# Filler products and new shares of expert work around a banded-attention plus two-layer expert kernel's searches, and weight requests split in two

## What was changed

Three things are edited. (1) `keep_busy` issues 128x128 products of the identity into `HB[0]`, whose results nobody reads: in search 0 three or six behind each round's count and more behind the later steps, and in search 1 six behind each of the first two rounds. (2) `room` gives other shares: search 1 nothing in its first two rounds and then 6 units a round, every later search 8 units ahead of its rounds and 9 in each. (3) SyncE requests W1 of the second layer once the last `layer1` on its buffer is done (`h_mm`, `h2_mm`), and W2, as before, once that tile's `layer2` is (`y_mm`, `y2_mm`).

```diff
+            def load_w1(e, par):
+                sp.dma_start(W1[:, par, :]...).then_inc(s[f"w_in{par}"], 16)
+
+            def load_w2(e, par):
+                sp.dma_start(W2[:, par, :]...).then_inc(s[f"w2_in{par}"], 16)
+
             sp.wait_ge(s["teA_ready"], 1)
             for k in range(KA):
+                e = sp.value_load(teA_i[0:1, k:k + 1], min_val=0, max_val=E - 1)
+                if k < 2:
+                    sp.wait_ge(s["h_mm"], FC * (E - 1 + k))
+                else:
+                    sp.wait_ge(s["h2_mm"], 2 * (k - 1))
+                load_w1(e, k % 2)
                 if k < 2:
                     sp.wait_ge(s["y_mm"], CT * (E - 1 + k))
                 else:
                     sp.wait_ge(s["y2_mm"], START + k - 1)
-                e = sp.value_load(teA_i[0:1, k:k + 1], min_val=0, max_val=E - 1)
-                load_weights(w1b, w2b, e, k % 2)
+                load_w2(e, k % 2)
             for e in range(2):
+                sp.wait_ge(s["h2_mm"], 2 * (KA - 1 + e))
+                load_w1(e, e)
                 sp.wait_ge(s["y2_mm"], START + KA - 1 + e)
-                load_weights(w1b, w2b, e, e)
+                load_w2(e, e)
...
             for n in range(2, E):
                 with sp.If(n < loaded):
                     last = sp.value_load(list_i[0:1, 1, n - 2:n - 1], min_val=0, max_val=NSLOT)
+                    e = sp.value_load(list_i[0:1, 0, n:n + 1], min_val=0, max_val=E - 1)
+                    wait(sp, "h2_mm", 2 * KA + 2 * last)
+                    load_w1(e, n % 2)
                     wait(sp, "y2_mm", START + KA + last)
-                    e = sp.value_load(list_i[0:1, 0, n:n + 1], min_val=0, max_val=E - 1)
-                    load_weights(w1b, w2b, e, n % 2)
+                    load_w2(e, n % 2)
...
             def room(w):
                 if w == 1:
-                    rounds = [0, 6] + [4] * 5 + [9] * (ROUNDS - 7)
-                elif w < 4:
-                    rounds = [4, 7 if w == 2 else 4] + [9] * (ROUNDS - 2)
-                else:
-                    rounds = [9] * ROUNDS
-                return [0 if w == 1 else 4] + rounds + [15, 28, 4, 6 if w < 5 else 12]
+                    return [0] + [0, 0, 6] + [6] * (ROUNDS - 3) + [15, 28, 4, 8]
+                return [8] + [9] * ROUNDS + [15, 28, 4, 6 if w < 5 else 8]
...
+            def keep_busy(w, count):
+                if w == 0:
+                    for _ in range(count):
+                        mm(HB[0][:, 0:128], ident[:, :], ident[:, :], start=True, stop=True)
...
                 for n in range(ROUNDS):
...
+                    keep_busy(w, 3 if n < NT // 2 else 6)
+                    if w == 1 and n < 2:
+                        keep_busy(0, 6)
                     work(q[1 + n])
                 pe.wait_ge(s["tau_diag"], w + 1)
                 mm(TAU, ones8[:, :], diag[:, :], start=True, stop=True).then_inc(s["tau_mm"], 1)
+                keep_busy(w, 14)
                 work(q[ROUNDS + 1])
                 pe.wait_ge(s["rows_ready"], w + 1)
                 mm(BAS, tri[:, :], rowt[:, :], start=True, stop=True)
                 mm(BASN, ones_bf[:, :], rowt[:, :], start=True, stop=True).then_inc(s["base_mm"], 1)
+                keep_busy(w, 22)
                 work(q[ROUNDS + 2])
                 fold(w)
                 work(q[ROUNDS + 3])
+                keep_busy(w, 2)
                 ids(w)
+                keep_busy(w, 5)
                 work(q[ROUNDS + 4])
```

More of the change, by code:

```diff
@@ L395, in _ @@
                     load_closed(2 * i + par + 2, par)
+            def load_w1(e, par):
+                sp.dma_start(W1[:, par, :].rearrange("p (c f) -> p c f", c=KC),
+                             w1b[bass.ds(e, 1), :, :].rearrange("o (c p) f -> p (o c) f", p=128)).then_inc(s[f"w_in{par}"], 16)
+            def load_w2(e, par):
+                sp.dma_start(W2[:, par, :].rearrange("p (c f) -> p c f", c=FC),
+                             w2b[bass.ds(e, 1), :, :].rearrange("o (c p) f -> p (o c) f", p=128)).then_inc(s[f"w2_in{par}"], 16)
             sp.wait_ge(s["teA_ready"], 1)
             for k in range(KA):
+                e = sp.value_load(teA_i[0:1, k:k + 1], min_val=0, max_val=E - 1)
[4 more added lines that the diff above has]
+                load_w1(e, k % 2)
                 if k < 2:
```

## What the kernel has to compute

```python
# first expert layer: N, D, E, F = 3072, 512, 8, 1024
cap = N // E
logits = x @ w_gate
for idx in np.argsort(-logits.flatten()):
    tok, e = idx // E, idx % E
    if assigned[tok] >= 0 or counts[e] >= cap:
        continue
    assigned[tok] = e
    counts[e] += 1
for e in range(E):
    mask = assigned == e
    out[mask] = np.maximum(x[mask] @ w1[e], 0.0) @ w2[e]
# second expert layer, on out
do_compute = x @ w_skip > 0
e_idx = np.argmax(xc @ w_gate, axis=1)
for e in range(E):
    mask = e_idx == e
    y[mask] = gate_w[mask, None] * (np.maximum(xc[mask] @ w1[e], 0.0) @ w2[e])
out[do_compute] = xc + y
```

## Baseline

| what | value |
| --- | --- |
| time, median of 3 runs | 942.91 us (942.81 to 944.79) |
| profiled execution: its time, its span | 941.44 us, 939.7 us |
| TensorE matmul busy | 851.5 us (91% of the span) |
| VectorE busy | 469.6 us (50%) |
| ScalarE busy, GpSimd busy | 227.7 us, 220.0 us |
| mean granted TensorE clock | 0.965 of full speed |

### One profiled run, no edit

The page is one execution under the profiler, slowest core; times in us unless marked ns, Lnnn a source line. Parts: engine busy times, 40 slices in busy tenths (PEclk is TensorE's granted clock), DMA queues, the critical chain, the costliest instruction groups (busy, mean ns, idle before and its releaser), DMA issues.

```text
span 939.7 us, 14076 instructions
## 1 busy us (share of the span) xinstructions
PE 851.5 (91%) x4242; PEld 500.6 (53%) x4243; DVE 469.6 (50%) x2130; ACT 227.7 (24%) x698; POOL 220.0 (23%) x321
## 2 busy tenths in 40 slices
PE   5899998626999899999999999999999999999992
PEld 4789887413545364645545464645544444444441
DVE  8689885776676767767666662521910000000000
ACT  4466664401121120212121121202111112111120
POOL 4678873001030202021020202020021111112120
PEclk8899999956999999999999999999999999999996
DMA  7978741533160706152432507345887855115110
GB/s 211 277 215 239 208 144 25 218 140 123 40 241 0 257 23 234 45 204 77 157 123 74 183 23 257 134 157 202 296 297 280 313 214 205 40 33 204 33 34 3
DMA packets 58291, 145.36 MB, mean 155 GB/s; under 512 B 5840, under 2 KB 10448, under 8 KB 58240
## 3 DMA queue, kind: packets, MB, share of 16 engines
q1 hardware_dynamic: 43624, 114.63, 35.5%
q0 software_dynamic: 6960, 21.69, 7.1%
q10 hardware_dynamic: 7656, 8.36, 2.7%
HBM read 119.83 MB, written 23.59 MB: 153 GB/s over the span
## 4 chain that ended last, share of the span: by engine, by line
PE 75%; DVE 11%; DMA 7%; issue 3%; POOL 2%; SPq 0%; DVEq 0%; ACT 0%; POOLq 0%
PE bank L1307 18%; PE bank L1321 14%; PE bank L1440 11%; PE bank L1418 11%; DMA W<-in_moe_w 5%; PE bank L1188 3%; DVE junk L908 3%; PE bank L1210 3%; PE bank L1197 2%; PE bank L1465 2%; PE bank L1224 2%; PE bank L1375 2%; PE bank L1429 1%; DMA vw<-vs 1%; PE bank L1296 1%
## 5 line engine op out<-in xcount | busy, mean ns | idle before, releaser
L1321 PE MATMUL bank<-W,hT 128*128 128x512 f32 x384 | 180.7, 603 | 0.0
L1307 PE MATMUL bank<-xgT,W 128*128 128x384 f32 x512 | 180.1, 498 | 0.6 <-ACT xgT L677 0.6
L908 DVE TENSOR_SCALAR_CACHE_REDUCE junk<-Vt,cand 128x192 bf16<-128x192 f32 x376 | 136.1, 409 | 4.8
L1418 PE MATMUL bank<-W,x2T 128*128 (+1 forms) x288 | 127.1, 593 | 2.9 <-SPq L409 1.4
L1440 PE MATMUL bank<-W,h2T 128*128 (+1 forms) x288 | 127.9, 597 | 0.2
L1064 DVE SCALAR_TENSOR_TENSOR o<-bank,gate,x 128x512 f32<-128x512 f32 x18 | 13.5, 750 | 228.9 <-PE bank L1440 228.8
L1307 PEld LDWEIGHTS bank<-xgT,W 128*128 128x128 f32 x512 | 91.2, 192 | 54.2 <-issue 3.4
L1321 PEld LDWEIGHTS bank<-W,hT 128*128 128x128 f32 x384 | 66.7, 191 | 55.4 <-issue 52.6
L1418 PEld LDWEIGHTS bank<-W,x2T 128*128 128x128 f32 x288 | 54.2, 190 | 71.4 <-issue 71.4
L1440 PEld LDWEIGHTS bank<-W,h2T 128*128 128x128 f32 x288 | 53.2, 190 | 63.9 <-issue 63.4
L748 ACT ACTIVATE h<-bank 128x512 f32<-128x512 f32 x36 | 21.5, 597 | 221.4 <-PE bank L1418 221.4
(11 more groups left out here) (275 smaller groups left out, 1062.3 us busy)
## 6 DMA issues: line engine op xcount, KB each, us to landing
W<-in_moe_w SPq DMA_DIRECT2D x38, 2048.0 KB, 7.7
vw<-in_vwin SPq DMA_DIRECT2D x16, 576.0 KB
qc<-in_qT SPq DMA_DIRECT2D x16, 384.0 KB, 6.7
kc<-in_kT SPq DMA_DIRECT2D x16, 384.0 KB, 7.5
vb<-in_vblk SPq DMA_DIRECT2D x16, 384.0 KB, 6.6
x_rows<-xr SPq DMA_DIRECT2D x24, 256.0 KB, 2.1
y_rows<-yb ACTq DMA_DIRECT2D x24, 256.0 KB
vw<-vs ACTq DMA_DIRECT2D x14, 144.0 KB
```

What stands on the lines that cost most here:

```text
L908: ins = ve.tensor_scalar(junk[:, c, :], Vt[:, :], cand[:, c:c + 1].bitcast(fp32), 0.0, ALU.is_ge, ALU.add, accum_out=cnt[:, c:c + 1])
L1307: ins = mm(HB[r % 2][:, 0:CAP], w1[:, c, 128 * r:128 * r + 128], xgT[:, c, :], start=(c == 0), stop=(c == KC - 1))
L1321: ins = mm(YB[j % 2][:, :], hT[:, r, 128 * j:128 * j + 128], w2[:, r, :], start=(r == 0), stop=(r == FC - 1))
L1418: ins = mm(HB2[h][:, :], x2T[par][:, c, :], W1[:, bass.ds(wb, 1), c * F + 512 * h:c * F + 512 * h + 512].rearrange("p o f -> p (o f)"), st ...
```

## Expected

TensorE was taken as the limit nearly everywhere from the second search on, VectorE's chain in the first. Terms 0.5 + 4.5 + 2.8 = 7.8 us took 942.9 to 935.1 us, stated as 935.5 us, range 931.5 to 940.

## On the chip

The edit saved 0.65% of the run time.

| what | before | after |
| --- | --- | --- |
| time, median of 20 runs each | 943.33 us | 937.77 us |
| range of the runs | 940.62 to 953.44 us | 933.98 to 945.17 us |
| ratio after to before, 95% interval | | 0.9935 (0.9913 to 0.9957) |
| profiled execution: its time, its span | 941.44 us, 939.7 us | 938.46 us, 936.7 us |
| TensorE matmul busy | 851.5 us | 875.2 us, filler products included |

The change is 6.1 us faster by the ratio, with an interval of 4 to 8 us. The sign and the range of the prediction held; its sum of 7.8 us was larger than the gain, and one of its terms had the wrong sign.

The account below looks back on a forecast made before the run.

Parts of the forecast that it names:

- TensorE is the limit from the second search on: Searches 1 onward: TensorE limits nearly everywhere, so filled idle time and its clock move the end; search 0 hangs on VectorE's chain.
- 4.5 were predicted: Searches 2 and 3 and what follows: eight units ahead and full rounds fill most idle TensorE time, about 4.5 us gained.
- The weight term: Second layer: the two weight waits of 1.44 and 1.36 us end, 2.8 us gained.
- W1 7 us earlier: Second layer: W1 requested 7 us earlier, W2 no earlier, so each half has the rate to itself.
- the term for the opening: Searches 0 and 1: fillers, faster first products and smaller shares, less the repayment of 26 units, gain 0.5 us.
- the fillers' cost: First rounds of search 0: three more fillers behind transposes at the low clock cost about 1 us.
- the gain in search 0: End of search 0: fillers raise the clock but give the chain only about 1 us, its own products being short.
- search 1 itself: Search 1: ends some 6 us earlier with 26 units less in its rounds, 5.8 us to be made up.
- The way to a slower kernel that the prediction named: Searches 0 and 1: unrepaid units, low clock and delayed counts lose about 10 us against 7 gained, 946 us; slower 0.03.
- Its third part: Search 1: its smaller shares leave 26 units unrepaid, within the about 10 us lost.

## Looking back

### Why the prediction was right, and where a step of it was wrong

The time fell from 943.33 to 937.77 us (ratio 0.9935, 0.9913 to 0.9957), and the prediction had 935.5 us in a range of 931.5 to 940. Stages are compared here from the first search's transposes of V to the last products, 749.6 us before and 743.7 us after, since the attention ahead of them varies by some us from run to run. A search opens with its transposes of V, and a unit is the measure of expert work in the list, 0.22 us of TensorE each.

**The main cause is idle TensorE time taken away in two places.** The new shares of expert work give 4.0 us: without fillers but with shares and weight requests that stretch takes 742.2 us, and with the weight requests alone 746.1 us. The earlier W1 requests give 3.4 us: alone they bring it from 749.6 to 746.1 us, and were timed at a ratio of 0.9951 (0.9932 to 0.9969). The fillers give nothing net (2.3 us lost in search 0, 2.2 us won in search 1). In the profiled run after, a scatter that landed late cost 1.4 us besides, and whether that belongs to the fillers is open (below). 4.0 + 3.4 + 0 - 1.4 is 6.0 us, against the 5.9 measured. By timed medians the kernel without any fillers was further below the one before than the changed kernel is (ratio 0.9893, 0.9847 to 0.9939, from four runs), but the two intervals overlap.

**The mechanism "TensorE is the limit from the second search on" held from search 2 on, but not in search 1.** The openings of searches 2 and 3 had 1.5 and 2.6 us idle and have none after the change. From the opening of search 2 to the second layer both kernels take 372 us, the changed one with 24 units more, which are 5.3 us at 0.22 us each. So 4.9 us of idle time went, where 4.5 were predicted. That has the late scatter in it: the kernel without fillers, which did the same 24 units more, took 371.2 us, so 6.3 us went there and the term was too small. In search 1 TensorE still stood idle for 7.6 of 48.3 us after the change (8.3 of 53.2 before).

**The weight term held: 2.8 us predicted, 3.7 measured.** Two tiles waited 1.44 and 1.36 us for an expert's weights; afterwards none waits. The distances of the tiles shrank by 1.6 and 1.5 us at these two and by 0.6 us in all at three tiles between and behind them. These tiles wait for a signal that SyncE gives once both halves have landed. In the kernel before that was 15.8 and 14.7 us behind the request for W2, which went out 0.4 to 0.5 us behind that for W1. In the kernel after W1 went out 10.6 and 3.0 us ahead of W2, and W2 landed 10.0 and 12.6 us behind its own request. The prediction had W1 7 us earlier; the second request came less early, as SyncE waits for one expert's halves before it requests the next. That the wait doesn't move to W2 was shown by the run with this part alone: its tiles follow each other in 15.33 us.

**The step that failed is the term for the opening: a gain of 0.5 us was predicted, a loss of 2.7 us measured** (search 0 2.3 us longer, search 1 4.9 us shorter, 5.3 us of units put off). Three sizes in it were off.

First, the fillers' cost. The prediction set about 1 us in the first rounds, from the length of transposes at the low clock. Two rounds took 5.73 us with fillers and 3.83 without, so 1.9 us. A filler is a full fp32 product and goes in two instructions: fourteen of them fill 3.39 us at the full clock, 0.24 us each, while eight transposes of the same shape take 1.04 us, 0.13 each. The page "TensorE: Matmul & The Clock Gate" of the Trainium skill, under Terms, says that on trn2 weight loads and matmuls have a transpose mode that is four times faster for FP32. The rows here agree in direction, but the factor is about two.

Second, the gain in search 0. About 1 us was predicted for its chain at the higher clock. Behind the last round the chain did get shorter, 13.08 instead of 13.59 us from the products of the threshold to the next opening. But the six fillers behind each of the last two counts held up what follows: from the last count but one to the products of the threshold it is 3.00 us instead of 2.28. Without any fillers search 0 took 46.30 us, and with the late ones alone, at a mean clock of 0.93 instead of 0.74, 46.46 us. The gain of the clock lies where TensorE has long work: 1.2 us in the transposes of the gathered rows and 1.4 us in the first products of search 1.

Third, search 1 itself. It was to end some 6 us earlier and ended 4.9 us earlier, and without any fillers only 2.7 us (50.47 instead of 53.16 us), for 5.3 us of units put off. A round with nine units took 2.05 us from count to count before, and one with six takes 1.91 us now and leaves TensorE idle for 0.33 us of it. So such rounds go at the pace of VectorE's chain, and a unit taken out of them does not shorten them by its 0.22 us. The prediction took TensorE for the limit there too.

**The way to a slower kernel that the prediction named was in part real.** It said that fillers could delay counts in search 0, and they did, by 1.9 us in the first rounds and 0.7 in the last. It said that the low clock could stay through search 1's first products, and it didn't (1.00 over the whole of search 1). Its third part, that the smaller shares of search 1 are not paid back, was false for the change as it stands, and for a reason that the prediction didn't have. It treated the units put off in search 1 as a price, paid back by filling the later openings. They are also what allows that filling. The next expert's rows can be transposed only when their gather has landed, 6.4 us behind the opening of search 2 and 6.9 or 7.2 us behind that of search 3 where a kernel waited for them. The changed kernel gets to them 7.3 us behind the opening of search 3 (324.97 after 317.66 us), with at most 0.4 us to spare. With the old shares in search 1 and the new ones behind, the list gets there 24 units earlier in every search, TensorE waits 4.2 to 4.9 us in each from search 3 on, its clock was 0.51 behind the one of 4.9 us, and the kernel takes 974.83 us, beside 945.14 us for the kernel before. With seven instead of six units a round in search 1, waits of 2.5 and 1.9 us are in searches 3 and 4 and the time is 948.08 us, no faster than the kernel before (945.56 us). With the new search 1 and the old later shares it is 945.07 us, no faster either in spite of the weights. By the stages, where the weight requests alone take 746.1 us, each half of the shares alone is a loss (751.3 us with the new search 1, 783.6 us with the new later searches, fillers included in both); together they gain 4.0 us.

**What stays open is 1.4 us in the profiled run after.** Ahead of the second layer its TensorE stands 1.22 us at the totals of the routing:

```profile
600.17 0.18 PE L1420 MATMUL bank<-row,tri 128*128 128x8 bf16 x1 [1.22 <-DVE row L1092]
```

VectorE had waited for GpSimd's copy of the token numbers, and GpSimd for a scatter of output rows: 3.63 us, instead of 2.07 us in the run without fillers in the first rounds. The scatter is issued within 0.02 us at the same time in both. The wait of TensorE was seen again in three of the other kernels (1.27, 1.33 and 1.74 us). These and the kernel after are the four profiled kernels with fillers behind the transposes of the first twelve rounds; the four without them don't have it. Scatters as late are in other searches of kernels without these fillers too (GpSimd waited 3.15 us for one in the kernel before, 3.31 us in the one with the late fillers alone), where nothing hangs on them. So the record doesn't say whether the fillers bring the delay, in which case they cost 1.4 us net, or whether it falls there by chance. What delays the scatter was not tried.

### What to carry to other kernels

When work is dealt into the gaps of a serial chain, the share of one stage isn't only an amount: it sets where in every later stage the next dependent item falls, above all when the later shares add up to one item's work. Before shares are raised, look up how many us lie between the landing of the data and its first use; here under half a us of slack in one search separated a gain of 6 us from none. Work taken out of a stage shortens it only while the engine that does it is the stage's limit. Filler products should go only where the engine is idle and the next long work is near, and are priced as full products at the clock that holds where they run.

### What the runs showed of the hardware

Behind a wait of 4.86 us TensorE was at the lower level of its clock (0.51 in 6 us of unbroken work behind it, that is, about 1.2 of 2.4 GHz). Behind a wait of 2.49 us, in the kernel with seven units, it was granted 0.50 from 324 to 326 us and 1.00 again from 328 us on; behind that kernel's wait of 1.87 us it stayed at 1.00. The Trainium skill's page "TensorE: Matmul & The Clock Gate", under "What's actually happening", has the same two levels.

Transposes with one short count a round kept the clock up. In the kernel before, TensorE did only counts and fp32 transposes from 180 to 190 us:

```profile
180.00:190.00 10.00, 5.69 (x47) 4.38 (x45) 7.95 (x55) 5.91 (x12) 0.00 (x0) 1.00 0.76 281
```

The clock was 1.00 over that stretch and fell only after the last transpose (0.87 from 190 to 192 us, 0.50 behind that). The same page, in Part 4, says that the gate doesn't open for transpose mode. Here the measurement decides: the fillers behind these transposes were not needed, as the run without them also had 1.00 from 180 to 190 us.
